# A reordered beginning and identity products on TensorE in a fused attention and two-FFN kernel

### What is the reference?

```python
def _attn_ref(q, k, v, n_global, n_local):        # q, k, v: (2, 8, 768, 64)
    scores = 1 / sqrt(D) * q @ k^T
    keep = (key < n_global) | ((rel >= 0) & (rel < n_local))    # rel = query - key; 8 and 96
    dist = where(is_global & ~is_local, n_local, abs(rel))
    scores = where(keep, scores - slopes[h] * dist, -1e9)
    return softmax(scores) @ v

def _moe_ref(x, w_in, w_out, g_ln):               # 512 -> 1024 -> 512
    h = x @ w_in
    solu = h * softmax(h)
    ln = (solu - mean(solu)) / sqrt(var(solu) + 1e-6) * g_ln
    return ln @ w_out

def _moe2_ref(x, w_gate, w_val, w_out, rms_g):    # 512 -> 1536 -> 512
    xn = x / sqrt(mean(x * x) + 1e-6) * rms_g
    return (silu(xn @ w_gate) * (xn @ w_val)) @ w_out

x = attention(q, k, v) as (1536, 512); x = _moe_ref(x); out = _moe2_ref(x)
```

### Which lines change?

- The order of the first transfers: all four query-key pairs of tile 0, V, the first weight block, then two pairs of tile 1; the second weight block is asked for at the end of tile -1. The bounds and the gains are asked for by ScalarE's queue. V of a tile goes in two transfers, of 112 and of 4 of its 116 partitions.
- The gains are loaded as rows, turned by TensorE and copied to columns by ScalarE.
- VectorE makes the biases of the first two heads; GpSimd makes the other six, and splits the second weight block. `general_known` is found after the first logits.
- Rounding and splitting of the weight blocks stand at other pairs, and in tile 0 x is turned, rounded and split before other work of pair 0; the first FFN's products of tile 0 run half a pair earlier.
- TensorE multiplies the identity by itself into `y_acc`, which nobody reads: 18 products before the gains are turned, 3 after the first scores, and in tile -1 three after each pair's scores and three after each pair's products with V.

```diff
@@ -31,6 +31,9 @@
 HALF = WIN // 2
+V_ROWS = 112
+LEAD = 18
+FILL = 3
 MASKED = 1e30
...
@@ -103,8 +106,9 @@
         ident = sbuf(whole, "ident", [P, P])
-        gln_col = sbuf(whole, "gln_col", [P, K1])
-        rms_col = sbuf(whole, "rms_col", [P, KM])
+        gain_rows = sbuf(whole, "gain_rows", [K1 + KM, P])
+        gain_cols = sbuf(whole, "gain_cols", [P, K1 + KM])
+        gln_col, rms_col = gain_cols[:, 0:K1], gain_cols[:, K1:K1 + KM]
         silu_warm = sbuf(whole, "silu_warm", [P, 1])
...
@@ -203,10 +207,13 @@
         ident_done = sem("ident_done")
-        cols_loaded = sem("cols_loaded")
+        gains_loaded = sem("gains_loaded")
+        gains_turned = sem("gains_turned")
+        cols_ready = sem("cols_ready")
         staged = [sem("staged_even"), sem("staged_odd")]
...
         w_split = sem("w_split")
+        w_in1_split = sem("w_in1_split")
         qk_loaded = [sem(f"qk_loaded_{p}") for p in range(pairs)]
...
@@ -216,6 +223,7 @@
         bias_first = sem("bias_first")
+        bias_rest = sem("bias_rest")
         bias_others = sem("bias_others")
...
@@ -326,16 +334,23 @@
+        def wait_split(engine, c):
+
+            if c == 1:
+                engine.wait_ge(w_in1_split, 2)
+            else:
+                engine.wait_ge(w_split, 2 if c == 0 else 2 * c)
+
         def load_block(sp, c):
             if c >= 2:
-                sp.wait_ge(w_split, 2 * (c - 1))
+                wait_split(sp, c - 2)
             sp.dma_start(staging[:, c % 2], source[plan[c]]).then_inc(staged[c % 2], 16)
...
             if kind in ("gate", "val"):
-                return rms_col[:]
+                return rms_col
             return None
...
@@ -356,7 +371,6 @@
                 return
-            act.wait_ge(cols_loaded, 32)
             for k in ks:
...
@@ -369,6 +383,7 @@
             dve.wait_ge(w_rounded, 2 * c + half + 1)
+            dve.wait_ge(cols_ready, 1)
             if gain is None:
...
@@ -380,13 +395,14 @@
-        round_1 = {(-1, 0): [(0, 0)], (-1, 1): [(0, 1)], (-1, 2): [(1, 0)], (-1, 3): [(1, 1)],
-                   (0, 0): [(2, 0)], (0, 1): [(2, 1)], (1, 0): [(3, 0)], (1, 1): [(3, 1)],
+        round_1 = {(-1, 1): [(0, 0)], (-1, 2): [(0, 1)], (0, 0): [(1, 0), (1, 1)],
+                   (0, 2): [(2, 0)], (0, 3): [(2, 1)], (1, 0): [(3, 0)], (1, 1): [(3, 1)],
                    (tiles - 4, 0): [(4, 0)], (tiles - 4, 3): [(4, 1)],
...
         split_1[tiles - 1, 3] = split_1.pop((tiles - 1, 2))
+        del split_1[0, 1]
         round_2 = {3: [9], 4: [10], 5: [11], 6: [12]}
...
@@ -414,8 +430,9 @@
                     sp.wait_ge(mixed_ready, pairs * (a - 1))
-                sp.dma_start(v_in[:, even], v_windows[a].rearrange("p (a n) -> p a n", a=2)
-                             ).then_inc(v_loaded[even], 16)
+                window = v_windows[a].rearrange("p (a n) -> p a n", a=2)
+                for rows in (slice(0, V_ROWS), slice(V_ROWS, HALF)):
+                    sp.dma_start(v_in[rows, even], window[rows]).then_inc(v_loaded[even], 16)
...
@@ -476,18 +493,12 @@
-            for i, n in enumerate((n_global, n_local)):
-                sp.dma_start(bounds_i[:, i, :], n.bitcast(I32).partition_broadcast(P)).then_inc(bounds_in, 16)
-            load_qk(0, 0)
-            load_qk(0, 1)
+            for p in range(pairs):
+                load_qk(0, p)
             load_v(0, 0)
             load_block(sp, 0)
-            load_qk(0, 2)
-            load_qk(0, 3)
-            load_block(sp, 1)
-            with nc.allow_non_contiguous_dma(reason="the gains as columns"):
-                sp.dma_start(gln_col[:], g_ln.rearrange("(k p) -> p k", p=P)).then_inc(cols_loaded, 16)
-                sp.dma_start(rms_col[:], rms_g.rearrange("(k p) -> p k", p=P)).then_inc(cols_loaded, 16)
+            load_qk(1, 0)
+            load_qk(1, 1)
             sp.wait_ge(general_known, 1)
...
@@ -496,10 +507,15 @@
                 for p in range(pairs):
-                    if is_tile(a + 1):
+                    first = known(t) and t == 0
+                    if first and p == 0:
+                        finish_x(t, general)
+                    if is_tile(a + 1) and not (known(t) and t < 0 and p < 2):
                         load_qk(a + 1, p)
-                    if p == 1 and is_tile(t):
+                    if p == 1 and is_tile(t) and not first:
                         finish_x(t, general)
+                if known(t) and t < 0:
+                    load_block(sp, 1)
                 if is_tile(a + 1):
...
@@ -602,6 +618,11 @@
+            pool.wait_ge(dist_done, 1)
+            for h in range(2, heads):
+                slope = 2.0 ** (-8.0 * (h + 1) / heads)
+                pool.tensor_scalar(bias[:, 0, h, :], dist[:, 0], -slope / S_SCALE, None, ALU.mult
+                                   ).then_inc(bias_rest, 1)
             pool.wait_ge(general_known, 1)
...
@@ -615,6 +636,10 @@
                                    ).then_inc(bias_others, 1)
+            for half in range(2):
+                hi, lo, raw, _ = half_block(1, half)
+                pool.wait_ge(w_rounded, 2 * 1 + half + 1)
+                pool.tensor_tensor(lo, raw, hi.bitcast(F32), ALU.subtract).then_inc(w_in1_split, 1)
             pool.wait_ge(bias_others, heads)
...
@@ -730,6 +755,8 @@
                     n = pairs * a + p
+                    if known(t) and t == 0 and p == 0:
+                        round_x(t, even)
                     if p == 2 and is_tile(t - 1):
...
@@ -738,7 +765,7 @@
                     copy_turned(n, p)
-                    if p == 0 and is_tile(t):
+                    if p == 0 and is_tile(t) and not (known(t) and t == 0):
                         round_x(t, even)
...
@@ -760,8 +787,14 @@
+            for i, n in enumerate((n_global, n_local)):
+                act.dma_start(bounds_i[:, i, :], n.bitcast(I32).partition_broadcast(P)).then_inc(bounds_in, 16)
+            act.dma_start(gain_rows[0:K1], g_ln.rearrange("(k p) -> k p", p=P)).then_inc(gains_loaded, 16)
+            act.dma_start(gain_rows[K1:], rms_g.rearrange("(k p) -> k p", p=P)).then_inc(gains_loaded, 16)
             round_qk(0, 0)
             round_qk(1, 1)
+            act.wait_ge(gains_turned, 1)
+            nc.scalar.activation(gain_cols[:], turned_x[:, 0:K1 + KM], ACT.Copy).then_inc(cols_ready, 1)
             exp_pair(0, 0, 0)
...
@@ -811,22 +844,13 @@
                                            in1=bounds_f[:, :, 0], op0=ALU.mult, op1=ALU.add).then_inc(setup, 1)
-            dve.wait_ge(setup, 3)
-
-            nc.vector.tensor_scalar(general_f[:], bounds[:, 0:1], float(GLOBAL), None, ALU.is_gt).then_inc(setup, 1)
-            dve.wait_ge(setup, 4)
-            nc.vector.scalar_tensor_tensor(out=general_f[:], in0=bounds[:, 1:2], scalar=float(PREV + 1),
-                                           in1=general_f[:], op0=ALU.is_gt, op1=ALU.max).then_inc(setup, 1)
-            dve.wait_ge(setup, 5)
-            nc.vector.scalar_tensor_tensor(out=general_i[:], in0=bounds[:, 1:2], scalar=1.0,
-                                           in1=general_f[:], op0=ALU.is_lt, op1=ALU.max).then_inc(general_known, 1)
-
-
             DIST_STEPS = 7
+            DISTANCE = (3, 12)
             def start_distance(v):
-                at = 5 + DIST_STEPS * v
+                at = DISTANCE[v]
                 dve.wait_ge(iota_done, 7)
+                dve.wait_ge(setup, at)
...
@@ -850,13 +874,23 @@
-            def set_bias(p):
+            def set_bias():
                 dve.wait_ge(dist_done, 1)
-                for h in (2 * p, 2 * p + 1):
+                for h in range(2):
                     slope = 2.0 ** (-8.0 * (h + 1) / heads)
...
                                             ).then_inc(bias_first, 1)
+
+            def find_general():
+                dve.wait_ge(setup, 10)
+                nc.vector.tensor_scalar(general_f[:], bounds[:, 0:1], float(GLOBAL), None, ALU.is_gt).then_inc(setup, 1)
+                dve.wait_ge(setup, 11)
+                nc.vector.scalar_tensor_tensor(out=general_f[:], in0=bounds[:, 1:2], scalar=float(PREV + 1),
+                                               in1=general_f[:], op0=ALU.is_gt, op1=ALU.max).then_inc(setup, 1)
+                dve.wait_ge(setup, 12)
+                nc.vector.scalar_tensor_tensor(out=general_i[:], in0=bounds[:, 1:2], scalar=1.0,
+                                               in1=general_f[:], op0=ALU.is_lt, op1=ALU.max).then_inc(general_known, 1)
...
@@ -947,7 +981,9 @@
                 if known(n) and n < pairs:
-                    dve.wait_ge(bias_first, 2 * (p + 1))
+                    dve.wait_ge(bias_first, 2)
+                    if p > 0:
+                        dve.wait_ge(bias_rest, 2 * p)
                 if known(n) and n == pairs:
...
@@ -1084,6 +1120,8 @@
                     take_logits(n + 1, 1 - even if p < pairs - 1 else even, (p + 1) % pairs)
+                    if known(t) and t == 0 and p == 0:
+                        split_x(t, even)
```

(41 more changed lines are left out.)

### What did one profiled run look like?

How to read it: one execution, slowest core, us unless ns; L and a number is a source line. 1 busy time by engine, 2 the same in 40 slices (tenths; PEclk the granted TensorE clock), 3 DMA queues, 4 the chain that set the end, 5 groups by cost and what they waited for, 6 DMA issues and landing times.

```text
span 596.7 us, 10660 instructions
## 1 busy us (share of the span) xinstructions
PE 566.4 (95%) x3696; PEld 511.4 (86%) x3696; DVE 305.0 (51%) x786; ACT 258.1 (43%) x597; POOL 74.6 (13%) x215
## 2 busy tenths in 40 slices
PE   2488999999999999999999999999999999999997
PEld 1477888888888888878899999999999999999996
DVE  5478788777877898868455223222222222231211
ACT  2566756655665677646454212221222222222112
POOL 1240220222112205213010010001001000100000
PEclk9998799999999999999999999999999999999999
DMA  7676464433443343232532100010020000000000
GB/s 171 185 192 163 132 182 125 121 101 101 124 113 103 105 126 96 83 135 82 176 109 93 49 23 2 1 70 1 1 70 0 0 0 35 0 0 36 2 1 36
DMA packets 22965, 46.95 MB, mean 79 GB/s; under 512 B 4128, under 2 KB 4128, under 8 KB 22928
## 3 DMA queue, kind: packets, MB, share of 16 engines
q1 hardware_dynamic: 22928, 46.48, 26.8%
HBM read 40.18 MB, written 6.29 MB: 78 GB/s over the span
## 4 chain that ended last, share of the span: by engine, by line
PE 78%; DVE 9%; DMA 3%; issue 3%; POOL 3%; ACT 2%; SPq 1%; ACTq 0%; DVEq 0%
PE hidden L396 9%; PE hidden L397 8%; PE hidden L398 8%; PE mixed L1211 5%; PE mixed L396 3%; PE mixed L397 3%; PE scores_b L396 3%; PE scores_b L397 3%; PE scores_b L398 3%; PE mixed L398 3%; PE turned L396 3%; PE turned L397 3%; PE scores_a L397 3%; PE turned L398 3%; PE scores_a L396 3%
## 5 line engine op out<-in xcount | busy, mean ns | idle before, releaser
L708 ACT ACTIVATE act_hi<-act_sb 128x256 fp32r<-128x256 f32 x72 | 30.1, 418 | 108.7 <-DVE act_sb L1070 108.7
L1211 PEld LDWEIGHTS mixed<-v_in,probs_t 116*128 116x128 f32 x384 | 55.3, 210 | 14.5 <-ACT probs_t L659 10.8
L1211 PE MATMUL mixed<-v_in,probs_t 116*128 116x64 f32 x384 | 54.2, 289 | 9.8 <-ACT probs_t L659 9.8
L1070 DVE TENSOR_TENSOR act_sb<-mixed,silu 128x256 f32<-128x256 f32 x36 | 15.3, 425 | 93.7 <-PE mixed L398 93.1
L1070 DVE TENSOR_TENSOR act_sb<-turned,silu 128x256 f32<-128x256 f32 x36 | 15.3, 424 | 89.0 <-PE turned L398 86.5
L396 PE MATMUL hidden<-down_hi,act_hi 128*128 128x512 f32 x144 | 57.0, 396 | 0.1
L397 PE MATMUL hidden<-down_lo,act_hi 128*128 128x512 f32 x144 | 56.9, 395 | 0.0
L398 PE MATMUL hidden<-down_hi,act_lo 128*128 128x512 f32 x144 | 56.7, 394 | 0.0
L659 ACT ACTIVATE probs_t<-turned 116x512 f32<-116x512 f32 x48 | 28.7, 597 | 60.7 <-PE turned L1196 60.7
L1075 DVE TENSOR_TENSOR act_lo<-act_sb,act_hi 128x256 fp32r<-128x256 f32 x72 | 30.6, 425 | 34.9 <-ACT act_hi L708 34.9
L649 ACT ACTIVATE probs<-logits,neg_max 128x232 f32<-128x232 f32 x96 | 45.7, 482 | 5.8 <-DVE neg_max L961 5.8
(11 more groups left out here) (140 smaller groups left out, 1537.2 us busy)
## 6 DMA issues: line engine op xcount, KB each, us to landing
qk_raw<-qk_pairs SPq DMA_DIRECT2D x96, 180.0 KB, 3.5
v_in<-v_windows SPq DMA_DIRECT2D x12, 464.0 KB
staging<-w_gate SPq DMA_DIRECT2D x3, 1024.0 KB, 6.5
staging<-w_val SPq DMA_DIRECT2D x3, 1024.0 KB, 5.5
y_spill<-y_out SPq DMA_DIRECT2D x12, 256.0 KB, 8.4
staging<-w_down SPq DMA_DIRECT2D x3, 1024.0 KB, 5.5
y_in<-y_spill SPq DMA_DIRECT2D x6, 512.0 KB, 3.7
out<-o_sb SPq DMA_DIRECT2D x12, 256.0 KB, 2.1
```

The costliest lines, as they stand in the source:

```text
L708: nc.scalar.activation(act_hi[:, slot], act_sb[:, slot], ACT.Copy).then_inc(act_rounded, 1)
L1070: nc.vector.tensor_tensor(act_sb[:, slot], val_ps[slot][:, 0:WIDE], silu[:, slot], ALU.mult).then_inc(act_ready, 1)
L1211: ins = pe.matmul(mixed[:, head * d:(head + 1) * d], probs_t[:, p % 2, h, half], v_in[:, even, half, head * d:(head + 1) * d], start=(half ...
```

### What were the times without the change?

| what | value |
|---|---|
| time, median of 3 | 599.11 us (598.56 to 600.30) |
| span of the profiled execution | 596.7 us |
| PE busy | 566.4 us, 95% of the span |
| PEld, DVE, ACT, POOL busy | 86%, 51%, 43%, 13% |
| chain that ended last | PE 78%, DVE 9%, DMA 3%, issue 3%, POOL 3%, ACT 2% |
| mean granted TensorE clock | 0.991 |

### What did the forecast say?

The prediction took TensorE's wait for transfers, then the chain from the second distance to `x`, to bound the beginning: 599.1 - 9.5 (`x` earlier) - 0.5 (identity products) = 589 us, range 583.5 to 593.5.

### What happened to the run time?

Change in run time: -0.52%.

| kernel | median us | range | runs |
|---|---|---|---|
| before | 598.98 | 596.90 to 600.30 | 13 |
| changed | 595.37 | 594.47 to 598.96 | 13 |

The ratio is 0.9948, with a 95% interval of 0.9937 to 0.9959: 3.6 us less, where 10 were forecast, and outside the range given (583.5 to 593.5). The profiled execution of the changed kernel took 597.28 us, 1.9 over its median, at a span of 595.5. That of the kernel before has a span of 596.7, with the same 1.8 us on top 598.5, close to its median. So the two spans stand nearer to each other than the medians do.

The account below looks back on a forecast made before the run.

Parts of the forecast that it names:

- TensorE is nearly gapless afterwards, so the gain lasts to the end.: After `x` of tile 0 is turned, TensorE has almost no idle, so the 9.5 us gained remain to the end.
- TensorE's wait for the transfers: At the beginning, before the first `mixed` products at 22.47 us: 8.24 us of idle, said to go with all pairs first.
- `x` of tile 0 come 9.5 us earlier: Turning of the first tile's attention output, at 40.30 us before: about 9.5 us earlier through the chain before it.
- The second distance: Built by VectorE after splitting pair 2, before GpSimd's biases: ready at about 17.5 us instead of 26.06, 8.6 earlier.
- the 0.9 us forecast: The `k_lo` split before `x` no longer meets GpSimd's copy: 0.64 us instead of 1.52, about 0.9 us less.
- should just keep up: The weight splits moved to GpSimd were expected to come barely in time; no cost was put on them.
- strongest way to lose: GpSimd's splits, biases and copies come so late that TensorE's wait for the second `w_in` block outweighs the gain: 602 us.
- The identity products, put at 0.5 us: Three products fill some 0.6 us of each TensorE wait of 1 to 2 us, for the clock: about 0.5 us net.
- most of the beginning would stay slow: Despite the identity products, TensorE's clock was expected to stay low for most of the beginning; no separate size.
- it would fall before tile 1: TensorE's clock was expected to fall again before tile 1, as after the 1.42 us idle at 56.02 before.
- a clock that stays high through tiles 0 and 1: Strongest case on the good side: TensorE's products stay fast through both tiles, about 8 us more gained, 581 us.

### Why was the prediction wrong?

**The main cause.** The change rebuilds the beginning so that the attention output `x` of the first tile (tile 0) is turned 9.1 us earlier, at 31.24 us instead of 40.30. But it also puts that `x` and the first FFN's products ahead of the attention work of the next tile, and that is the largest single loss that was found. TensorE takes its products in the order of its program, so scores and probs that are ready stand behind work that still waits. From the turning of `x` of tile 0 to that of tile 1 it takes 27.4 us instead of 19.4, and VectorE waits 9.9 us for scores there instead of 1.8. With the old order of tile 0 put back on TensorE, ScalarE and VectorE, and all else kept, the kernel took 592.56 us instead of 595.37; the new order alone, put into the kernel before, made it 5.8 us slower (604.58 against 598.79). Both were measured, and the ratios' intervals lie apart. The 2.8 us are less than half of the 6.4 us that are missing from the 10 forecast.

**The step that failed: "TensorE is nearly gapless afterwards, so the gain lasts to the end."** That was read from a tile 0 in the old order; the diff changes this order, and no price was put on it. Behind tile 0 the sentence holds (537.0 and 536.9 us from `x` of tile 1 to the end in the two traces). Within tile 0 it failed by 8.0 us in the traced execution, which took 597.28 us, 1.9 over the median.

**The removed wait and the time of `x`.** The prediction had TensorE's wait for the transfers go (8.24 us of idle), and `x` of tile 0 come 9.5 us earlier. The wait went (the first products with V start at 15.36 instead of 22.47 us), and `x` came 9.1 us earlier. The size came out by luck. The second distance was ready 6.8 us earlier and not 8.6 (GpSimd's biases start at 19.24, before at 26.06), while the eight biases took 6.70 us and not 9.13, so that they ended 9.2 us earlier. Then the chain changed: the logits no longer waited for the biases but for VectorE, and came 8.2 us earlier; the `k_lo` split, 0.64 us instead of 1.52, brought the 0.9 us forecast (0.63 or 0.64 is what all others of its kind took in the kernel before).

**The splits on GpSimd "should just keep up".** They did not: two subtractions of 128x1024 took 5.11 us there, against 2.36 on VectorE, and TensorE waited 2.23 us for them. The Trainium skill, GPSIMD Engine Reference, section 3.1, has GpSimd 1.96 times slower than VectorE in an addition of 2048 float32 elements; the runs are near it with 2.2 for both halves. They also slow VectorE: a split of 0.42 us took 2.47 beside them, and 0.42 again in the kernel without them. The Trainium skill, GPSIMD Engine Reference, section 1, lists GpSimd's SBUF interfaces as shared with VectorE, with contention when a VectorE instruction has two SBUF inputs, as this split does; the trace agrees. Yet this was not the main loss. With the split moved to VectorE alone the kernel took 595.34 us: the wait was gone, but `x` of tile 0 came 2.0 us later in the trace, 1.1 by later biases and 0.9 because GpSimd's bias copy now met the `k_lo` split in front of `x`. The prediction had named this place as its strongest way to lose, but with a size, 602 us, that would have outweighed the whole gain.

**The identity products, put at 0.5 us.** They are worth nothing that these runs can show: 596.60 without them and 595.37 with them in the changed kernel, 592.19 and 592.56 in the kernel with the old order, intervals overlapping both times. The forecast that most of the beginning would stay slow was wrong: the clock was high from 22 to 41 us. The forecast that it would fall before tile 1 was right (2.40 us of idle before 53.99 us, slow products after). The prediction had put a clock that stays high through tiles 0 and 1 at 8 us more. A faster TensorE in tile 0 did not help: with nineteen more identity products in its two waits the products stayed fast to 56 us in the traced execution, which took 595.46 us, as long as the changed kernel's median.

**What the sum comes to.** With the old order of tile 0, the split on VectorE, part of the rounding and splitting of w_out at other pairs, and no identity products, the kernel took 590.22 us, 8.6 less than before. So a gain near the 9.5 us forecast for the beginning can be had, though with edits that the change doesn't contain, so this doesn't prove the size. Of the 5.9 us between 9.5 and the 3.6 measured, 2.8 went into the order of tile 0, and 2.3 came back with the other three edits together, which were not taken apart. The remaining 0.8 us stay unexplained.

### What carries over to other kernels?

When a stage starts earlier, price the stage behind it anew, above all where the same diff reorders it: what was gapless in the old order says nothing about the new one. On an engine that takes its queue in order, put first what is ready, not what is most wanted; an early call for data that is not there yet holds back everything behind it. Look at who waits for whom in that stage: VectorE's 9.9 us for scores pointed to the order, while an edit that removed TensorE's wait of 2.23 us brought nothing. Such a sum of waits is a sign and not the loss: in a kernel of the new order with two weight splits at other pairs it fell to 1.9 us, other waits took its place, and the time stayed at 595.91.

### What did the runs show of the hardware?

- In these traces the granted clock reads 1.00 up to its first fall, even where the products are slow. In the kernel before the stretch from 40 to 46 us reads 1.00 while the 512-wide product takes 0.63 us; from 56 to 66 us it reads 0.52 at the same 0.63 us. So the mean clock of a whole execution says nothing of the slow products at its start. In the changed kernel, stretches of the trace read so (us, busy PE, PEld, DVE, ACT, POOL with counts, granted clock, DMA share, GB/s):

```profile
22.00:41.00 19.00, 14.14 (x107) 12.67 (x107) 13.66 (x31) 13.74 (x30) 9.10 (x8) 1.00 0.72 215
42.00:48.00 6.00, 6.00 (x22) 5.12 (x21) 2.30 (x7) 0.00 (x0) 0.67 (x1) 0.50 0.91 280
54.00:65.00 11.00, 10.13 (x40) 8.98 (x41) 9.54 (x27) 6.86 (x16) 3.97 (x9) 0.50 0.25 68
```

  The first is the high level, 2.4 GHz, with products of 0.40 us; the other two are the low one, 1.2 GHz, with 0.63. Shortly before the first fall TensorE had been idle 2.23 us, before the second 2.40 us.
- A VectorE subtraction with two SBUF inputs of 64x256 took 2.47 us beside a GpSimd subtraction of 128x1024, and 0.42 us in the kernel without it; one of 128x464 took 1.13 us beside it and 1.51 or 1.52 beside GpSimd's copy of 128x1856, 0.64 alone.
- Identity products can hold TensorE at the high clock through a stretch of short attention products: fast from 22 us on with them, and at 0.63 us still at 35.61 without.
- Eight GpSimd operations of 128x232 took 6.70 us in the changed kernel, 8.01 in the one with the split on VectorE and 9.13 in the kernel before, with operands of the same names and shapes. What sets their time no run isolated; VectorE's work beside them differs.
